# Attention sums and outputs computed as 64-column tiles of the TensorE array

**Trace summary.** The page is one execution under the profiler, slowest core; times in us unless marked ns, Lnnn a source line. Parts: engine busy times, 40 slices in busy tenths (PEclk is TensorE's granted clock), DMA queues, the critical chain, the costliest instruction groups (busy, mean ns, idle before and its releaser), DMA issues. The chain is left out here.

```text
span 1748.2 us, 30318 instructions
## 1 busy us (share of the span) xinstructions
PE 1707.3 (98%) x9347; PEld 1432.5 (82%) x9348; DVE 1147.7 (66%) x1998; ACT 757.3 (43%) x1744; POOL 456.6 (26%) x580
## 2 busy tenths in 40 slices
PE   7999999999999999999999999999899999999996
PEld 6888888887788888888888888888688888888885
DVE  5888888887867877787787777776633333232332
ACT  5777777775444444444454544433212111111111
POOL 2222222223333232323232323220222121121211
PEclk9999999999999999999999999999899999999999
DMA  4444444434553444435363535332261133115600
GB/s 164 136 154 142 146 148 141 156 119 148 194 184 144 165 160 157 166 137 185 132 190 138 186 138 187 133 109 97 80 235 49 36 140 129 47 37 220 245 32 17
DMA packets 82829, 241.55 MB, mean 138 GB/s; under 512 B 16065, under 2 KB 16450, under 8 KB 77392
## 3 DMA queue, kind: packets, MB, share of 16 engines
q1 hardware_dynamic: 72400, 212.29, 34.9%
q0 software_dynamic: 10368, 28.53, 4.9%
HBM read 144.28 MB, written 98.65 MB: 139 GB/s over the span
## 5 line engine op out<-in xcount | busy, mean ns | idle before, releaser
L933 PE MATMUL ps_y<-weights,g_hi 128*128 128x512 f32 x1152 | 355.7, 390 | 3.7 <-DVE g_lo L1219 3.7
L816 POOL TENSOR_TENSOR e_split<-e_split 128x512 fp32r<-128x512 f32 x128 | 165.2, 1291 | 449.2 <-ACT e_split L1049 449.2
L933 PEld LDWEIGHTS ps_y<-weights,g_hi 128*128 128x128 f32 x1152 | 215.6, 188 | 51.3 <-DVE g_lo L1219 6.6
L1043 ACT ACTIVATE angle<-angle,half_pi 128x512 f32<-128x512 f32 x144 | 104.4, 725 | 304.6 <-DVE angle L1239 304.6
L933 PE MATMUL ps_y<-weights,g_lo 128*128 128x512 f32 x576 | 224.4, 390 | 0.0
L917 PE MATMUL ps_h<-x_hi,weights 128*128 128x512 f32 x640 | 213.3, 394 | 0.2 <-issue 0.2
L1532 PE MATMUL ps_out<-weights,t_hi 128*128 (+1 forms) x624 | 196.6, 396 | 2.0 <-DVE t_lo L1717 2.0
L917 PE MATMUL ps_h<-x_odd,weights 128*128 128x512 f32 x768 | 187.4, 393 | 0.0
L1516 PE MATMUL ps_hid<-weights,r_hi 128*128 (+1 forms) x624 | 172.1, 398 | 1.9 <-DVE r_lo L1688 1.5
L917 PEld LDWEIGHTS ps_h<-x_odd,weights 128*128 128x128 f32 x768 | 142.4, 188 | 29.0
L1227 DVE TENSOR_SCALAR turns<-turns 128x512 f32<-128x512 f32 x144 | 76.7, 532 | 136.3 <-ACT turns L1027 127.9
(11 more groups left out here) (215 smaller groups left out, 3139.7 us busy)
## 6 DMA issues: line engine op xcount, KB each, us to landing
expert_weights_split<-e_split SPq DMA_DIRECT2D x128, 512.0 KB, 2.6
weights<-expert_weights_split SPq DMA_DIRECT2D x40, 1024.0 KB, 6.5
e_split<-in_moe_w SPq DMA_DIRECT2D x128, 256.0 KB, 2.7
vv<-in_v_pad SPq DMA_DIRECT2D x32, 640.0 KB, 3.9
place<-in_qk_t SPq DMA_DIRECT2D x16, 576.0 KB, 5.8
qk<-in_qk_t SPq DMA_DIRECT2D x16, 576.0 KB, 5.8
x_transposed<-room POOLq DMA_DIRECT2D x32, 288.0 KB, 5.5
x_rows<-place SPq DMA_DIRECT2D x9, 1024.0 KB, 5.2
```

Of the source, the lines that this page charges most:

```text
L816: nc.gpsimd.tensor_tensor(e_split[f % 2][:, 1, :], e_split[f % 2][:, 1, :].bitcast(F32), e_split[f % 2][:, 0, :].bitcast(F32), ALU.subtrac ...
L933: ins = nc.tensor.matmul(ps_y[j][:, :], x, wout_s[:, f, s, :], start=(f == 0 and n == 0), stop=(f == FT - 1 and n == 2))
L1043: nc.scalar.activation(angle[f % 2][:, :], angle[f % 2][:, :], ACT.Sin, bias=half_pi[:, 0:1], scale=-1.0).then_inc(cos_done, 1)
```

**Timings so far.**

| what | value |
|---|---|
| median of 3 runs | 1751.7 us (1749.82 to 1752.35) |
| the profiled execution's own time | 1749.79 us |
| its span | 1748.2 us |
| PE busy over the span | 1707.3 us (98%) |
| DVE busy over the span | 1147.7 us (66%) |
| ACT busy over the span | 757.3 us (43%) |
| from 200 to 250 us: PE, DVE, ACT busy | 49.43, 44.41, 36.70 us of 50 |
| granted TensorE clock there | 1.00 |

**Computes.**

```python
def phi(x):                                   # x: 8, 8, 576, 64;  w_phi: 64, 128
    proj = np.einsum('bhsd,df->bhsf', x, w_phi)
    proj = proj - np.max(np.abs(proj), axis=-1, keepdims=True)
    return np.concatenate([np.exp(proj), np.exp(-proj)], axis=-1)
q_p, k_p = (phi(q), phi(k))
kv = np.einsum('bhsf,bhsd->bhfd', k_p, v)
z = np.sum(k_p, axis=2)
num = np.einsum('bhsf,bhfd->bhsd', q_p, kv)
den = np.einsum('bhsf,bhf->bhs', q_p, z)[..., None] + 1e-06
attn = num / den
x = attn.transpose(0, 2, 1, 3).reshape(4608, 512)
# then x @ w_in, h * cos(h), @ w_out, and a layer of 8 experts with top-1 routing
```

**Modification.**

- Keys times values: each 128x128 stationary block of exp(k) becomes two blocks of 64 columns (features 0 to 63 and 64 to 127), and only 65 columns of v are streamed: 64 values and one column of ones. There are twice as many matmuls.
- The copy out of ps_kv becomes two copies: the 64 columns of sums, and the one column of key sums spread over 64 columns.
- Numerators and denominators go to two banks instead of one bank for each head: ps_den holds the denominators of both heads (each head in 64 partitions) and is computed first, ps_num the numerators of both. Each matmul has 64 stationary columns and 288 moving ones; there are twice as many.
- ScalarE copies all denominators in one instruction of 128 partitions instead of two of 64; VectorE multiplies in one of 128 partitions instead of two of 64.
- v is laid out with the values always first. Waits elsewhere follow the new counts.

```diff
@@ -186,8 +186,7 @@
             ps_k = [pb(f"ps_k{i}") for i in range(2)]
             ps_qT = pb("ps_qT")
             ps_kv = pb("ps_kv")
-            ps_num1, ps_num0 = pb("ps_num1"), pb("ps_num0")
-            ps_num = [ps_num0, ps_num1]
+            ps_num, ps_den = pb("ps_num"), pb("ps_den")
 
             consts = sem("consts")
             phi_in = sem("phi_in")
...
@@ -370,9 +369,11 @@
                         for s in range(2):
                             at = (2 * h + s) * P
                             for x in range(SPLIT):
-                                ins = nc.tensor.matmul(ps_kv[:, at:at + P], kp[mpar][:, (SPLIT - 1) * h + x, s, :],
-                                                       vv[mpar][:, SPLIT * h + x, :],
-                                                       start=(x == 0), stop=(x == SPLIT - 1))
+                                for half in (slice(0, P // 2), slice(P // 2, P)):
+                                    ins = nc.tensor.matmul(ps_kv[half, at:at + DH + 1],
+                                                           kp[mpar][:, (SPLIT - 1) * h + x, s, half],
+                                                           vv[mpar][:, SPLIT * h + x, 0:DH + 1],
+                                                           start=(x == 0), stop=(x == SPLIT - 1))
                         if h:
                             ins.then_inc(kv_done, 1)
 
...
@@ -385,13 +386,14 @@
 
                             pe.wait_ge(qexp_done, NC * (j + 1))
                             pe.wait_ge(kv_copied, j + 1)
-                        for h in range(2):
-
-                            wait(pe, xo_done, 4 * j + 2 * c + h - 1)
-                            at = h * SEQ + c * HS
+                        for bank, cols, free in ((ps_den, slice(DH, P), den_done), (ps_num, slice(0, DH), xo_done)):
+
+                            wait(pe, free, 2 * j + c)
                             for s in range(2):
-                                ins = nc.tensor.matmul(ps_num[h][:, 0:HS], kvs[jpar][:, 2 * h + s, :],
-                                                       eq[jpar][:, s, at:at + HS], start=(s == 0), stop=(s == 1))
+                                for h in range(2):
+                                    at = h * SEQ + c * HS
+                                    ins = nc.tensor.matmul(bank[h * DH:(h + 1) * DH, 0:HS], kvs[jpar][:, 2 * h + s, cols],
+                                                           eq[jpar][:, s, at:at + HS], start=(s == 0), stop=(s == 1))
                             ins.then_inc(num_done, 1)
 
                     if part != "end":
...
@@ -453,13 +455,10 @@
                         if not (mid, last)[c]:
                             return
                         j = m if c == 0 else m - 1
-                        for h in range(2):
-                            act.wait_ge(num_done, 4 * j + 2 * c + h + 1)
-
-                            wait(act, xo_done, 4 * (j - 1) + 2 * c + 2)
-                            nc.scalar.activation(rden[c][h * DH:(h + 1) * DH, :],
-                                                 ps_num[h][(1 - h) * DH:(2 - h) * DH, 0:HS],
-                                                 ACT.Copy, bias=1e-6).then_inc(den_done, 1)
+                        act.wait_ge(num_done, 4 * j + 2 * c + 1)
+
+                        wait(act, xo_done, 2 * (j - 1) + c + 1)
+                        nc.scalar.activation(rden[c][:, :], ps_den[:, 0:HS], ACT.Copy, bias=1e-6).then_inc(den_done, 1)
 
                     now, pair_before = (load, pair, i), (mid, mp, m)
                     if part != "end":
...
@@ -510,25 +509,26 @@
                         dve.wait_ge(kv_done, m + 1)
 
                         wait(dve, num_done, 4 * (m - 1))
-                        nc.vector.tensor_copy(kvs[mpar].rearrange("p g w -> p (g w)"),
-                                              ps_kv[:, :]).then_inc(kv_copied, 1)
+                        sums = ps_kv[:, :].rearrange("p (g w) -> p g w", w=P)
+                        nc.vector.tensor_copy(kvs[mpar][:, :, 0:DH], sums[:, :, 0:DH])
+                        nc.vector.tensor_copy(kvs[mpar][:, :, DH:P],
+                                              sums[:, :, DH:DH + 1].to_broadcast([P, 4, DH])).then_inc(kv_copied, 1)
 
                     def normalise(c, between=lambda: None):
                         if not (mid, last)[c]:
                             between()
                             return
                         j, (jn, jpar) = (m, mp) if c == 0 else (m - 1, (n - 1, par))
-                        dve.wait_ge(den_done, 4 * j + 2 * c + 2)
+                        dve.wait_ge(den_done, 2 * j + c + 1)
                         nc.vector.reciprocal(rden[c][:, :], rden[c][:, :]).then_inc(rden_done, 1)
                         dve.wait_ge(rden_done, 2 * j + c + 1)
                         if c == 0:
 
                             wait(dve, xo_stored[jpar], 16 * jn)
                         between()
-                        for h in range(2):
-                            on = slice(h * DH, (h + 1) * DH)
-                            nc.vector.tensor_tensor(xo[jpar][on, c * HS:(c + 1) * HS], ps_num[h][on, 0:HS],
-                                                    rden[c][on, :], ALU.mult).then_inc(xo_done, 1)
+                        dve.wait_ge(num_done, 4 * j + 2 * c + 2)
+                        nc.vector.tensor_tensor(xo[jpar][:, c * HS:(c + 1) * HS], ps_num[:, 0:HS],
+                                                rden[c][:, :], ALU.mult).then_inc(xo_done, 1)
 
                     if part != "end":
                         subtract_max(0)
...
@@ -1745,9 +1745,8 @@
     v_pad = np.zeros((pairs, p, tiles + 1, 2 * d), v.dtype)
     for t in range(tiles + 1):
         one = slice(0, half if t == first - 1 else p) if t < first else slice(half if t == first else 0, p)
-        at = 0 if t < first else d
-        v_pad[:, one, t, at:at + d] = rows[:, t if t < first else t - 1, one]
-        v_pad[:, one, t, d - at:2 * d - at] = 1.0
+        v_pad[:, one, t, 0:d] = rows[:, t if t < first else t - 1, one]
+        v_pad[:, one, t, d:2 * d] = 1.0
     w_in = np.asarray(inputs["moe_w_in"]).reshape(p, h * d // p, -1, 512).transpose(0, 2, 1, 3)
     modality = np.asarray(inputs["moe2_modality_id"]).reshape(b * s // p, p).T
     return {"qk_t": qk_t, "v_pad": v_pad.reshape(pairs, p, -1), "moe_w_in": w_in, "moe2_modality_id": modality}
```

More of the change, by code:

```diff
@@ L312, in step @@
                         on, par_was = before(pair, 2)
-                        pool.wait_ge(xo_done, 4 * (i - 1))
+                        pool.wait_ge(xo_done, 2 * (i - 1))
                         pool.dma_start(x_dram[2 * (on & 1) + par_was, :, on >> 1, :],
@@ L718, in body @@
                                 sp.wait_ge(num_done, 4 * PAIRS)
-                                sp.wait_ge(xo_done, 4 * PAIRS)
+                                sp.wait_ge(xo_done, 2 * PAIRS)
                                 load_x(1, 1)
@@ L925, in outputs @@
                             if f == 0 and first and j == BT - 1:
-                                pe.wait_ge(xo_done, 4 * PAIRS)
+                                pe.wait_ge(xo_done, 2 * PAIRS)
                             if f == 0:
```

**Effect.** Faster: a run takes 1.8% less time than it did.

The changed kernel takes 1719.4 us (median of 4 runs, 1718.96 to 1720.05) against 1751.6 us for the kernel before in the same session: ratio 0.9818, 95% interval 0.9801 to 0.9835, so 32 us less.

A forecast was written before the change was run, and what follows sets the result against it. The prediction took VectorE, at 10.6 us of work a pair, as the new bound, with a step of about 11.1 us instead of 12.3. Saving 1.2 us times 32 pairs, 38 us, gave 1714 us, range 1698 to 1743.

The forecast's parts named there:

- Column tiles overlap: Attention stage, TensorE: two 64-column tiles run at once, as the projections' row tiles do; numerators then stay at 4.4 us a pair.
- The sums were put at 2.3 us a pair: Key-value sums on TensorE: 40 pairs of 65 columns at about 0.056 us take 2.3 us instead of 4.8.
- The way to a slower kernel, no overlap: Column tiles of 128 rows do not overlap: numerators 8.8 us, step about 16 us, 1870 us; slower given 0.15.
- TensorE's own work: Attention stage: TensorE needs about 10.3 us a pair after the change, tile-shape cost included.
- More changes of tile shape: Attention stage, TensorE: more changes of tile shape take back 0.6 us a pair.
- VectorE becomes the bound, step 11.1 us: Attention stage: VectorE's step without waits falls from about 11.4 to 10.6 us and bounds; with waits about 11.1 us.
- about 0.8 us of work a pair: VectorE in attention: two multiplies of 0.45 us go, copies grow about 0.1 us; 0.8 us less a pair.
- its wait of 0.8 us before a reciprocal: VectorE in attention idles 0.8 us a step there; with denominators first, the wait should shrink but not vanish.
- The sum: Whole kernel: 1.2 us times 32 pairs gives 38 us off, 1714 us; faster given 0.80.
- The mixture layers: The layers after the attention stage: predicted not to change.

**Why the prediction was right in its direction and near in size, and which step was off.**

**The measured outcome and its cause.** The change took 32 us off 1751.6 us (ratio 0.9818, 0.9801 to 0.9835). The main cause is that the key-value sums of the first head of each pair got shorter on TensorE, 1.27 us instead of 2.32, because they are 64-column tiles that run two at a time, with 65 moving columns. With that one run of sums put back to 128x128 blocks and the rest of the change kept, the kernel took 1763.0 us: all of the gain went. The condition for it is the other half of the change. With the sums changed alone and the outputs left as they were, only 0.36% was gained; in that timeline the outputs wait for their bank and the second projection for late denominators. With the outputs changed and the sums of both heads left as they were, the kernel took 1763.5 us, 0.5% more than before. Which part of the other half matters was not tested.

**Column tiles overlap (predicted, right).** I took it from the row tiles of the projections that two tiles run at once. The run of 20 instructions in 2.40 us became 40 in 1.33 to 1.39 us, and the outputs with twice the instructions kept their length, 1.99 us against 2.04 from start to start. The Trainium skill, "TensorEngine Tiling (Array Packing)", section Key Properties, says that different tiles can load and multiply in parallel; the trace agrees, with these times. The sums were put at 2.3 us a pair and took 2.7, as a pair of tiles came every 0.07 us and not 0.056. The way to a slower kernel, no overlap, did not happen; its sum had a slip (4.4 us more for the outputs and 0.3 less for the sums is 4.1 us a step and 1883 us, not 3.7 and 1870). TensorE's own work was put at 10.3 us a step; the step less TensorE's wait of 0.81 us is 10.6.

**Which part of the sums matters (not predicted).** I had counted what both heads save. The second head's sums run beside ScalarE's exponentials; with them put back alone the kernel took 1726.2 us, ratio 0.9842, some 4 us of the 32. And I had priced the sums by moving columns, 65 for 128, with no term for loading the stationary blocks. With 65 moving columns and 128 stationary ones the kernel took 1763.4 us: fewer moving columns alone bring nothing. Smaller stationary blocks alone were not tried; the outputs, which got them with all 288 moving columns kept, did not get shorter, and an estimate from their 1.99 us (8 pairs, 0.86 ns a column) gives sums with 128 moving columns the old pace of 0.11 us. So the sums most likely needed both.

**More changes of tile shape (predicted 0.6 us a pair).** The sign was right. In the ring that sets the step, they cost about 0.33 us: with the first head's sums put back the step was 12.65 us against 12.32 before. That this is the price of the shape changes is read from where the stretches grew (0.05 to 0.14 us each), not tested by itself. The Trainium skill, "TensorEngine Tiling (Array Packing)", section Key Properties, says that a change of tiling mode drains the array; 0.44 us of idle time before a transposition that follows column-tiled outputs fits that, and the traces do not tell a drain from another cause.

**VectorE becomes the bound, step 11.1 us (the step that failed).** I expected VectorE, with 10.6 us of its own work, to set the step once TensorE needed less. VectorE did lose about 0.8 us of work a pair, and its wait of 0.8 us before a reciprocal nearly went. But the step became 11.37 us, and VectorE waits 0.7 us in it for the third projection. What holds it is a ring of both other engines: 8.22 us of TensorE from third projection to second transposition and 3.15 us until ScalarE's exponentials free the bank of the third projection. The wait that shows it is TensorE's, 0.81 us a step for ScalarE. In the kernel before (9.13 and 3.19 us) the same exponentials ended at the same time as TensorE's own work beside them, so its trace leaves open which held the step; the runs with one head's sums put back show that only the sums in the ring pay. I read two engines with little idle time as two separate bounds and did not follow who waited for whom. With those key exponentials moved ahead of the query ones, which takes them out of the ring, the step fell to 11.03 us, still above VectorE's 10.6.

**The sum.** I had 1.2 us times 32, 38 us off, and 1714 us; it was 0.95 times 32, 30 us before the first mixture layer, and 1719.4 us, in the range. That the forecast came so near is in part luck: the 1.2 us stood for VectorE's limit, and the 0.95 us is what the ring lost. The mixture layers took 1342.4 and 1341.7 us, unchanged as forecast.

**What to carry to other kernels.**

In a software pipeline whose engines are all nearly busy, find the ring of waits that closes in each step and look for the wait that ends last in it; a run of matmuls that lies beside another engine's stretch costs little while there is slack (here 0.14 us for 1.0 us more), and the same run inside the ring costs all of its time. When short matmuls each come with a new stationary block, reckon both the stationary and the moving columns: here fewer moving columns alone gained nothing, and smaller blocks side by side with the same moving columns kept the outputs' length. Two parts of a change can be worth little or less than nothing each and much together, so try them alone and together.

**What the runs showed of the hardware.**

- 20 float32 instructions with 128 stationary columns took 2.40 us with 128 moving columns and 2.34 to 2.45 us with 65.
- 40 such instructions with 64 stationary columns, in pairs of column tiles, and 65 moving ones took 1.33 to 1.39 us.
- Two column tiles with different moving operands ran side by side at the pace of one: 16 instructions of 288 columns in 1.99 us, against 8 in 2.04.
- Where neighbouring matmuls came to differ in tile shape the stretch grew by 0.05 to 0.14 us a place, although up to 0.44 us of idle time shows in the weight loads' rows there.
